# Pooled attention into a gated projection: the maximum pass in two row tiles over twin queries, in a regrouped pipeline

## The edit

The queries' high parts get a copy of their own, `q_twin`, which has them in both halves of the partitions, and the maximum pass contracts over 64 partitions instead of 128: even chunks read partitions 0 to 63 of `q_twin` and `k_high`, odd chunks 64 to 127, so two neighbouring matmuls use two row tiles of the array. It then computes high times high alone (before, high and low queries times high keys); the scores themselves are as before. The turn is regrouped into five groups of at most four chunks, two score tiles and two value tiles, and three value tiles of a head fall into the next turn. The chunks' last, number 14, stands in the fourth group. The maxima are turned by a broadcast transpose, so that the row lies in one partition ahead of the four DMAs. VectorE splits the queries before it inverts and stores, the score matmuls wait for that split (the maximum pass for the twin copy), and the inverted denominators are turned into PSUM (`den_ps`) instead of SBUF, where the store reads them.

```diff
--- before.py
+++ after.py
@@ -70,8 +70,9 @@
         q_both = sb("q_both", [P, 3, SQ], fp32r, attn)
+        q_twin = sb("q_twin", [P, 2, SQ], fp32r, attn)
         q_row = sb("q_row", [P, 2, QT * P], fp32r, attn)
-        THEN_FREE = 5 * S + 3 * SQ + 2 * QT * P
+        THEN_FREE = 5 * S + 5 * SQ + 2 * QT * P
 
@@ -80,10 +81,9 @@
         rden_col = sb("rden_col", [P, QB], fp32, attn)
-        rden = sb("rden", [P, QB, 32], fp32, attn)
         chunk_max = sb("chunk_max", [P, QT, CH], fp32, attn)
-        neg_max = sb("neg_max", [P, 32], fp32r, attn)
-        max_turned = sb("max_turned", [P, 2, 32], fp32r, attn)
+        neg_max = sb("neg_max", [P, QT], fp32r, attn)
+        max_turned = sb("max_turned", [P, 2, QT * 32], fp32r, attn)
         st_ps = [pb(f"st_ps{r}", [P, 2, 512], attn) for r in range(2)]
@@ -121,6 +121,7 @@
         q_rounded = sem("q_rounded")
+        q_twinned = sem("q_twinned")
         k_split = sem("k_split")
@@ -167,6 +168,9 @@
         def heads_of(m):
...
 
+        CHUNKS = [range(0, 4), range(4, 8), range(8, 12), range(12, NX), range(0)]
+        VALUES = [[(1, 6), (1, 7)], [(1, 8)], [(0, 0), (0, 1)], [(0, 2), (0, 3)], [(0, 4), (0, 5)]]
+
         block = keep.enter_context(nc.Block())
@@ -196,8 +200,8 @@
                 for b in range(4):
-                    sp.dma_start(row[:, :, b, :], max_turned[32 * b:32 * b + QT, n % 2, :].bitcast(fp32)
-                                 ).then_inc(row_set[n % 2], 16)
+                    sp.dma_start(row[:, :, b, :], max_turned[32 * b:32 * b + 1, n % 2, :].bitcast(fp32).rearrange(
+                        "o (j c) -> o j c", c=32)).then_inc(row_set[n % 2], 16)
 
@@ -235,6 +239,7 @@
                     pool.wait_ge(q_split, n - 1)
+                    pool.wait_ge(q_rounded, n - 1)
                 nc.gpsimd.tensor_tensor(q_sum[:, n % 2, :], q_raw[:, n % 2, 0, :], q_raw[:, n % 2, 1, :],
@@ -324,9 +329,12 @@
                 act.wait_ge(q_pooled, n + 1)
+                if n >= 2:
+                    act.wait_ge(smax_scored, NX * (n - 1))
+                nc.scalar.activation(q_twin[:, n % 2, :], q_sum[:, n % 2, :], ACT.Copy).then_inc(q_twinned, 1)
                 if n >= 3:
                     act.wait_ge(scored, KT * (n - 2))
-                nc.scalar.activation(q_both[:, n % 3, :], q_sum[:, n % 2, :], ACT.Copy).then_inc(q_rounded, 1)
+                nc.scalar.activation(q_both[0:D, n % 3, :], q_sum[0:D, n % 2, :], ACT.Copy).then_inc(q_rounded, 1)
 
             def place_q(n):
@@ -334,7 +342,7 @@
                     act.wait_ge(scored, KT * (n - 1))
-                nc.scalar.activation(q_row[0:D, n % 2, 0:SQ], q_both[0:D, n % 3, :].bitcast(fp32),
+                nc.scalar.activation(q_row[0:D, n % 2, 0:SQ], q_both[0:D, n % 3, 0:SQ].bitcast(fp32),
                                      ACT.Copy).then_inc(q_placed, 1)
...
             def copy_pv(n):
@@ -379,18 +387,16 @@
                             high_x(0)
-                    if t == 2:
+                    if t == 3:
                         copy_pv(n - 1)
-                    if t == 3:
+                    if t == 4:
                         round_w(n - FIRST_PIECE)
-                    if t == 4:
-                        round_k(n + 2, 0)
                         if n == HEADS - 1:
...
                     if t == 5:
-                        round_k(n + 2, 1)
-                    if t == 6:
                         round_q(n + 2)
+                    if t in (6, 7):
+                        round_k(n + 2, t - 6)
 
@@ -419,8 +425,7 @@
         def _(dve):
...
             nc.vector.memset(k_low[D:ROW, :, :].bitcast(fp32), 1.0)
-            nc.vector.memset(chunk_max[:, :, :], 0.0)
-            nc.vector.memset(neg_max[:, :].bitcast(fp32), 0.0).then_inc(fills, 1)
+            nc.vector.memset(chunk_max[:, :, :], 0.0).then_inc(fills, 1)
             dve.wait_ge(fills, 1)
...
             def reduce_scores(n, o):
@@ -437,12 +442,13 @@
                 dve.wait_ge(smax_reduced, NX * (n + 1))
-                nc.vector.reduce_max(neg_max[:, 0:QT], chunk_max[:, :, :], AX.X, negate=True).then_inc(max_found, 1)
+                nc.vector.reduce_max(neg_max[:, :], chunk_max[:, :, :], AX.X, negate=True).then_inc(max_found, 1)
                 dve.wait_ge(max_found, n + 1)
...
                     dve.wait_ge(row_set[n % 2], 64 * (n // 2))
-                nc.vector.transpose(max_turned[:, n % 2, :].bitcast(fp32),
-                                    neg_max[:, :].bitcast(fp32)).then_inc(max_ready, 1)
+                nc.vector.transpose(max_turned[:, n % 2, :].bitcast(fp32).rearrange("p (j c) -> p j c", c=32),
+                                    neg_max[:, :].bitcast(fp32).unsqueeze(2).to_broadcast([P, QT, 32])
+                                    ).then_inc(max_ready, 1)
 
             def split_k(n, part):
@@ -457,10 +463,11 @@
             def split_q(n):
...
                     return
-                dve.wait_ge(q_rounded, n + 1)
-                low = q_both[D:P, n % 3, :]
-                nc.vector.tensor_tensor(low, q_sum[D:P, n % 2, :], low.bitcast(fp32),
-                                        ALU.subtract).then_inc(q_split, 1)
+                dve.wait_ge(q_twinned, n + 1)
+                if n >= 3:
+                    dve.wait_ge(scored, KT * (n - 2))
+                nc.vector.tensor_tensor(q_both[D:P, n % 3, :], q_sum[D:P, n % 2, :],
+                                        q_twin[D:P, n % 2, :].bitcast(fp32), ALU.subtract).then_inc(q_split, 1)
 
             def invert_den(n):
@@ -474,7 +481,7 @@
                 dve.wait_ge(recip_done, n + 1)
-                nc.vector.transpose(rden[:, :, :], rden_col[:, :].unsqueeze(2).to_broadcast([P, QB, 32])
+                nc.vector.transpose(den_ps[:, 0:QH].rearrange("p (b c) -> p b c", c=32), rden_col[:, :].unsqueeze(2).to_broadcast([P, QB, 32])
                                     ).then_inc(rden_ready, 1)
...
             def store_x(n):
@@ -488,7 +495,7 @@
                         xT[(h % 2) * D:(h % 2 + 1) * D, h // 2, at:at + QH], pv_sb[rows, :],
-                        rden[rows, :, :].rearrange("p b c -> p (b c)"), ALU.mult)
+                        den_ps[rows, 0:QH], ALU.mult)
                 last.then_inc(x_stored, 1)
...
             def max_of_h(m):
@@ -522,17 +529,17 @@
             for n in range(-2, HEADS):
-                for j in range(QT):
-                    for c in range(CH):
-                        reduce_scores(n + 1, CH * j + c)
-                    if j < 2:
-                        split_k(n + 1, j)
+                for i, chunks in enumerate(CHUNKS):
+                    for o in chunks:
+                        reduce_scores(n + 1, o)
+                    if i < 2:
+                        split_k(n + 1, i)
                 finish_max(n + 1)
+                split_q(n + 2)
                 invert_den(n - 1)
...
                     max_of_h(0)
-                split_q(n + 2)
 
@@ -563,6 +570,7 @@
                     pe.wait_ge(k_split, 2 * (n + 1))
+                    pe.wait_ge(q_split, n + 1)
                     pe.wait_ge(q_placed, n + 1)
@@ -584,11 +592,13 @@
                     pe.wait_ge(k_rounded, 2 * (n + 1))
-                    pe.wait_ge(q_split, n + 1)
+                    pe.wait_ge(q_twinned, n + 1)
                 if i >= 2:
                     pe.wait_ge(smax_reduced, i - 1)
-                nc.tensor.matmul(smax_ps[i % 2][0:rows, 0:CW], q_both[:, n % 3, j * P:j * P + rows],
-                                 k_high[:, n % 3, c * CW:(c + 1) * CW], start=True, stop=True).then_inc(smax_scored, 1)
+                half = slice(o % 2 * D, (o % 2 + 1) * D)
+                nc.tensor.matmul(smax_ps[i % 2][0:rows, 0:CW], q_twin[half, n % 2, j * P:j * P + rows],
+                                 k_high[half, n % 3, c * CW:(c + 1) * CW], start=True, stop=True
+                                 ).then_inc(smax_scored, 1)
 
             def weigh_values(n, t):
@@ -610,7 +620,7 @@
                 if n >= 1:
-                    pe.wait_ge(den_read, n)
+                    pe.wait_ge(x_stored, n)
                 g = KT * n + KT - 1
@@ -641,25 +651,23 @@
 
-            VALUES = {3: (0,), 4: (1,), 5: (2, 3), 6: (4,), 7: (5,), 8: (6,)}
             for n in range(-2, HEADS):
-                for t in range(KT):
-                    score(n, t)
-                    if t < QT:
-                        score_for_max(n + 1, CH * t)
-                    if t < 2:
-                        weigh_values(n - 1, KT - 2 + t)
-                    for e in VALUES.get(t, ()):
-                        weigh_values(n, e)
-                    if t < QT:
-                        score_for_max(n + 1, CH * t + 1)
-                        score_for_max(n + 1, CH * t + 2)
-                    if t == 5:
+                for i, chunks in enumerate(CHUNKS):
+                    for o in chunks[0:2]:
+                        score_for_max(n + 1, o)
+                    score(n, 2 * i)
+                    if 2 * i + 1 < KT:
```

(16 more changed lines are left out.)

## The computation

```python
def _attn_ref(q, k, v):                      # q, k, v: (4, 8, 1152, 64), fp32
    B, H, S, D = q.shape
    factor = 2
    scale = 1.0 / np.sqrt(D)
    q_pool = q.reshape(B, H, S // factor, factor, D).mean(axis=3)
    scores = scale * np.matmul(q_pool, k.transpose(0, 1, 3, 2))
    scores = scores - np.max(scores, axis=-1, keepdims=True)
    attn = np.exp(scores)
    attn = attn / (np.sum(attn, axis=-1, keepdims=True) + 1e-09)
    return np.matmul(attn, v).astype(np.float32)

def _moe_ref(x, w_in, w_out, g_ln):          # x: (2304, 512), w_in: (512, 1024), w_out: (1024, 512)
    h = x @ w_in
    h_max = np.max(h, axis=-1, keepdims=True)
    e = np.exp(h - h_max)
    sm = e / (np.sum(e, axis=-1, keepdims=True) + 1e-09)
    solu = h * sm
    mu = np.mean(solu, axis=-1, keepdims=True)
    var = np.mean((solu - mu) ** 2, axis=-1, keepdims=True)
    ln = (solu - mu) / np.sqrt(var + 1e-06) * g_ln
    return (ln @ w_out).astype(np.float32)
```

## Baseline

| | |
|---|---|
| time, median of 3 runs | 858.8 us (858.55 to 858.96) |
| the profiled execution, its own time | 855.89 us |
| its span, first to last instruction | 854.1 us |
| mean granted TensorE clock | 0.990 |
| busy: TensorE matmul / weight load | 769.4 us (90%) / 506.8 us (59%) |
| busy: VectorE / ScalarE / GpSimd | 593.1 (69%) / 342.5 (40%) / 412.6 us (48%) |
| chain of waits that ended last | TensorE 75%, VectorE 14%, issue 8%, DMA 1% |

### One profiled run, no edit

The page is one execution under the profiler, slowest core; times in us unless marked ns, Lnnn a source line. Parts: engine busy times, 40 slices in busy tenths (PEclk is TensorE's granted clock), DMA queues, the critical chain, the costliest instruction groups (busy, mean ns, idle before and its releaser), DMA issues.

```text
span 854.1 us, 11455 instructions
## 1 busy us (share of the span) xinstructions
PE 769.4 (90%) x4048; PEld 506.8 (59%) x4048; DVE 593.1 (69%) x1042; ACT 342.5 (40%) x573; POOL 412.6 (48%) x307
## 2 busy tenths in 40 slices
PE   4798989999898999989899998989969999999997
PEld 1555555555555555555555555555548888888885
DVE  6567887778788778778877778787356555555553
ACT  2254444444444544444444444444332222322322
POOL 1375566667566776555666555566622111111110
PEclk9999999999999999999999999999989999999999
DMA  5224223222222222222232222210200000000000
GB/s 193 69 85 182 70 72 109 70 70 96 72 70 78 103 70 70 85 83 70 72 107 72 70 75 93 70 56 1 99 0 13 25 25 26 13 25 25 25 25 25
DMA packets 18183, 56.91 MB, mean 67 GB/s; under 512 B 3280, under 2 KB 3280, under 8 KB 17872
## 3 DMA queue, kind: packets, MB, share of 16 engines
q1 hardware_dynamic: 18128, 56.19, 19.5%
HBM read 51.38 MB, written 4.72 MB: 66 GB/s over the span
## 4 chain that ended last, share of the span: by engine, by line
PE 75%; DVE 14%; issue 8%; DMA 1%; POOL 1%; SPq 0%; ACT 0%; POOLq 0%
PE pv_ps L603 18%; PE smax_ps L590 13%; PE h_ps L639 11%; PE y_ps L692 10%; PE st_ps L574 10%; PE st_ps L575 7%; DVE chunk_max L433 7%; DVE k_low L454 5%; PE den_ps L617 4%; PE zt_ps L674 2%; DMA k_raw<-in_k 1%; POOL p_sum L254 0%; DVE u_sb L509 0%; SPq L199 0%; DMA q_row<-max_turned 0%
## 5 line engine op out<-in xcount | busy, mean ns | idle before, releaser
L311 ACT ACTIVATE p_ring<-st_ps 128x576 f32<-128x576 f32 x288 | 187.7, 652 | 343.8 <-PE st_ps L575 341.1
L254 POOL TENSOR_TENSOR p_sum<-p_sum,p_ring 128x576 f32<-128x576 f32 x192 | 272.4, 1419 | 96.7 <-ACT p_ring L311 88.3
L433 DVE TENSOR_REDUCE chunk_max<-smax_ps 128x1 f32<-128x384 f32 (+1 forms) x480 | 251.3, 550 | 80.8 <-PE smax_ps L590 74.1
L590 PE MATMUL smax_ps<-k_high,q_both 128*128 128x384 f32 (+1 forms) x480 | 179.9, 414 | 64.6 <-DVE chunk_max L433 31.6
L603 PE MATMUL pv_ps<-p_ring,v_sb 128*64 128x288 f32 x1152 | 198.1, 432 | 0.0
L574 PE MATMUL st_ps<-q_both,k_high 128*128 128x288 f32 x576 | 178.4, 323 | 5.1 <-DMA q_row<-max_turned 5.1
L590 PEld LDWEIGHTS smax_ps<-k_high,q_both 128*128 128x128 f32 (+1 forms) x480 | 81.6, 185 | 163.5 <-issue 90.7
L575 PE MATMUL st_ps<-q_row,k_low 65*128 65x288 f32 x576 | 165.5, 301 | 0.0
L574 PEld LDWEIGHTS st_ps<-q_both,k_high 128*128 128x128 f32 x576 | 111.0, 193 | 61.3 <-issue 59.8
L250 POOL TENSOR_TENSOR p_sum<-p_ring 128x576 f32<-128x576 f32 x32 | 52.1, 1628 | 141.4 <-ACT p_ring L311 141.4
L575 PEld LDWEIGHTS st_ps<-q_row,k_low 65*128 65x128 f32 x576 | 111.3, 193 | 0.3
(11 more groups left out here) (55 smaller groups left out, 734.3 us busy)
## 6 DMA issues: line engine op xcount, KB each, us to landing
q_raw<-in_q SPq DMA_DIRECT2D x32, 576.0 KB, 3.8
k_raw<-in_k SPq DMA_DIRECT2D x32, 576.0 KB, 3.8
v_sb<-in_v SPq DMA_DIRECT2D x32, 288.0 KB, 4.1
out<-y_sb SPq DMA_DIRECT2D x18, 256.0 KB, 2.0
q_row<-max_turned SPq DMA_DIRECT2D x128, 0.6 KB
w_in_raw<-in_w_in SPq DMA_DIRECT2D x1, 2048.0 KB, 7.7
w_out_raw<-in_w_out SPq DMA_DIRECT2D x1, 2048.0 KB, 9.2
g_sb<-in_g_ln SPq DMA_DIRECT2D x1, 4.0 KB, 7.4
```

What stands on the lines that cost most here:

```text
L254: nc.gpsimd.tensor_tensor(total, total, p_ring[:, g % RING, :], ALU.add).then_inc(p_summed, 1)
L311: nc.scalar.activation(p_ring[:, g % RING, :].rearrange("p (g c) -> p g c", g=2), st_ps[g % 2][:, :, 0:QH], ACT.Exp, scale=SM_SCALE).then_ ...
L433: nc.vector.reduce_max(chunk_max[0:rows, j, c:c + 1], smax_ps[i % 2][0:rows, 0:CW], AX.X).then_inc(smax_reduced, 1)
L590: nc.tensor.matmul(smax_ps[i % 2][0:rows, 0:CW], q_both[:, n % 3, j * P:j * P + rows], k_high[:, n % 3, c * CW:(c + 1) * CW], start=True, ...
```

## Expected

TensorE was taken to bound the kernel at 18.57 us a head; 3.6 us saved less 1.8 us of new wait, net 1.8 times 32, gave 858.8 - 58 = 800.8, predicted as 801 us, range 772 to 834.

## Measured

Slower: a run takes 8.8% more time than it did.

The changed kernel takes 938.87 us (median of 4, 927.15 to 943.85) against 858.88 us before (858.55 to 860.72): 1.088 times as long, 95% interval 1.082 to 1.094. It is slower by 80 us, where 58 us less had been forecast.

What follows compares the result with a forecast made beforehand.

Steps and rivals of the forecast that it cites:

- The tiles save about 1.2 us a head: Maximum matmuls on TensorE, busy 5.6 us a head: run as pairs in two row tiles, estimated 1.2 us less.
- Two visits to the values fewer, and no gaps, save 2.4 us: TensorE, each head: two value visits fewer save about 0.6 us, and gaps of 1.8 us go.
- the pause at the head: Start of each head: TensorE waits 0.84 us for split queries behind VectorE's slow stores; expected to go.
- The 31.6 us behind the reductions: TensorE's gaps behind the reductions, 31.6 us in all, 1.0 us a head; expected to go.
- A new wait of 1.8 us a head for the row: Before a head's first score: row's DMAs and delay of 5.13 us, about 3.3 us covered by other work, 1.8 left.
- The sum: Whole kernel: 3.6 us saved, 1.8 back, net 1.8 us a head; times 32 is 58 us off 858.8.
- The way it could end slower: Row tiles not overlapping, costly shape changes, row's wait 3 us: head about 19.0 us, time 872; slower given 0.07.

## Afterwards

### Why the prediction was wrong

The change was forecast at 801 us, and it took 938.9, against 858.9 before. The main cause is TensorE's clock, a term that the forecast did not have: the mean granted clock fell from 0.990 to 0.838, so that about (1 - 0.838) x 2 x 937.6 = 304 us of the execution ran at 1.2 GHz instead of some 17. A head took 21.3 us on the mean, where it would have taken about 17.1 at full clock (estimated below); by this estimate the clock costs some 130 us.

**What lowers the clock is the half-filled array of the maximum pass.** With the 64-row matmuls alone put into the old kernel it took 1000.7 us at a clock of 0.848. With all rows put back in the changed kernel, and nothing else undone, it took 848.6 us at 0.966. The nearest comparison has the new order in both, matmuls one after the other in both, and a wait for the row of maxima of 55.5 and 55.4 us in all: with 128 rows 848.6 us at 0.966, with 64 rows in one tile 992.1 us at 0.815. At full clock the two are 0.4 us a head apart, 13 of the 143 us. TensorE is shown over 90% busy in that slow kernel, so its busy share doesn't say whether the clock holds. Repeating each maximum matmul in its tile, which is pure extra work, made the changed kernel faster, 904.3 us, at 0.92 to 0.947; rows times columns of the maximum pass are then what they are with full rows. Changes of tile shape are not the main cause: ten more a head in the old kernel, with its full matmuls kept, left the clock at 0.964 to 0.970 and cost 68 us against the old kernel timed beside it, about 46 of them at full clock, as pauses and the small matmuls' own time. Nor is every matmul on half of the rows harmful: half of the score matmuls read 65 of 128 rows in each of these kernels, the old one at 0.990 too. A maximum pass on 65 rows or more, in the shape of the full one, was not run, so the number of rows and the 64-row shape itself are kept apart only by the doubled pass, which has the shape for longer and the higher clock.

**The new wait makes it worse, and far more beside the tiles than alone.** In the new order with neither, the kernel took 825.0 us at a clock of 0.981; the wait for the row added 24 us (clock 0.966), the tiles 26 (0.924), both 114 (0.838). A part of what each costs alone is hidden in these times, since without the wait for the row TensorE waited 51.2 us (full rows) and 40.7 us (tiles) for VectorE's reductions; but the clock falls by more than the sum too. In the old order a wait of 1.5 us a head with full rows left the clock at 0.961. The Trainium skill, "TensorE: Matmul & The Clock Gate", section "What's actually happening", has the clock depend on how busy the array has recently been. The gaps here agree in direction (4.5 us a head lowered it to 0.888), but the runs show more than that page: which share of the rows works counts as well.

Point by point:

- *The tiles save about 1.2 us a head.* The mechanism was right, the size not: a pair lasts 0.44 us at full clock against 0.59 for a pair with full rows, but a visit to the maximum pass brings changes of shape (one tile in place of two, pairs of 0.61 us, makes a head of 17.9 us, 0.4 more than full rows). A head with full rows took 17.5 us (start to start of its first score), the changed one about 17.1 at full clock (estimated from a head of 18.84 us at a mean of 0.91): 0.4 us saved, and the clock lost. This is the step that failed, since it priced the pairs by their length and held the clock at its 0.990, with no reason given; the fall of the clock cost the 130 us above.
- *Two visits to the values fewer, and no gaps, save 2.4 us.* About right in sum, though not taken apart: the new order with full rows takes 17.5 us a head with 1.7 us of waiting for the row in it, so about 15.8 without (an estimate), against 18.57 before. That is 2.8 us for the two. No kernel ran at 15.8: with the wait taken out, or the maximum pass moved forward, a head at full clock took 16.9 to 17.5 us, with TensorE waiting for VectorE's reductions in it (46 to 51 us in all with full rows). The forecast left this second limit out; at full clock it would have cost little here, where the wait for the row stands in its place. Of the gaps, the pause at the head went as said: with the inverted denominators in PSUM alone, a store took 452 instead of 1535 ns and the old kernel 829.1 us, 0.9 us a head less. The 31.6 us behind the reductions did not go with it; they went with the new order.
- *A new wait of 1.8 us a head for the row.* It measured 63.0 us in all, 2.0 a head: right, and for the reason given.
- *The sum.* 858.8 - 58 was 16.8 us a head. At full clock about 17.1 would have stood there, 812 us by the same sum, inside the range of 772 to 834. The estimate of 812 and the measured 938.9 differ by 127 us, the clock's share.
- *The way it could end slower* was priced at 872 us, from tiles that do not overlap and dearer changes of shape. The tiles overlap (0.44 us a pair against 0.61 in one tile), and the time went past it by 67 us for a reason that it did not name.

What stays open: how the chip weighs rows against idle time. The runs show the direction of both and that they do more together than the sum, not a rule.

### What to carry to other kernels

Packing short contractions into row tiles shortens the matmuls, but before the saving is counted, look at the granted clock with the tiles alone in place: here 0.4 us a head of gain stood against a clock of 0.838, and with the maximum pass moved forward the tiles gained nothing even at full clock. If the clock is at stake, rows that are spare (a low part that can ride along, as in the old maximum pass) are better kept full. And the row that a serial chain of reduction, transpose and DMAs makes should be started early enough: moving the chunks into the first three groups, with full rows, removed the wait and gave 813.7 us, 5% under the kernel before.

### What the runs showed of the hardware that was not expected

- Added work on TensorE can make a kernel faster: 480 more matmuls, 904.3 instead of 938.9 us, at a clock of 0.92 to 0.947 instead of 0.838.
- A kernel whose TensorE is busy for 92% of its span can run at a mean clock of 0.815, when its maximum matmuls use 64 of 128 rows.
- One of two operands moved to PSUM took a VectorE store of 64x288 from 1535 to 452 ns beside GpSimd's additions. The Trainium skill, "SBUF — State Buffer", section "SBUF: two separate sides", says that a VectorE operation with two SBUF inputs and a GpSimd operation that reads SBUF lock each other out of a shared port pair; the trace agrees. With this move alone the key split, which still has both operands in SBUF, stayed at 745 ns (746 before); in the changed kernel, with its new order, it rose to 1078.
- Four small DMAs in a row, of 640 bytes each, took the queue 2.77 us from the first issue to the end of the last, and the score that needs them started 1.24 us later. Fewer of them in such a chain might shorten it, which was not tried.
